# Logs of the decay in two rounded parts, and a new order of the stages, in a complex linear attention with two expert layers behind it

**Trace summary.** The page is one execution under the profiler, slowest core; times in us unless marked ns, Lnnn a source line. Parts: engine busy times, 40 slices in busy tenths (PEclk is TensorE's granted clock), DMA queues, the critical chain, the costliest instruction groups (busy, mean ns, idle before and its releaser), DMA issues.

```text
span 980.4 us, 21529 instructions
## 1 busy us (share of the span) xinstructions
PE 873.8 (89%) x9314; PEld 777.6 (79%) x9314; DVE 549.9 (56%) x744; ACT 469.0 (48%) x636; POOL 66.6 (7%) x85
## 2 busy tenths in 40 slices
PE   2578999989988999999459999968999999999997
PEld 1366887887878888888459999966898989898987
DVE  3689697877889669745547677522313131413231
ACT  6878667858887668531136565411212121212111
POOL 3000000000000000000022353310000000000000
PEclk9579689878888879767569999987999999999999
DMA  8213222531541350161365576312010101000000
GB/s 171 56 33 67 49 70 47 114 84 34 115 102 51 80 114 11 41 221 57 133 221 197 184 243 217 112 42 73 1 65 1 65 1 58 7 33 1 25 9 33
DMA packets 155047, 79.31 MB, mean 81 GB/s; under 512 B 128131, under 2 KB 149404, under 8 KB 154946
## 3 DMA queue, kind: packets, MB, share of 16 engines
q1 hardware_dynamic: 152898, 72.39, 26.8%
q0 software_dynamic: 2048, 5.46, 1.6%
HBM read 61.36 MB, written 17.32 MB: 80 GB/s over the span
## 4 chain that ended last, share of the span: by engine, by line
PE 77%; ACT 7%; issue 6%; DVE 5%; DMA 4%; SPq 0%; POOL 0%; POOLq 0%; ACTq 0%; DVEq 0%
PE bank L591 8%; PE scores L575 8%; PE sums_bank L575 8%; PE bank L575 7%; PE bank L514 7%; PE bank L385 5%; PE bank L384 5%; PE bank L331 5%; PE bank L399 3%; DMA arena<-x_rows,arena 3%; PE sums_bank L312 3%; PE bank L422 3%; PE scores L367 2%; PE sums_bank L323 2%; PE sums_bank L298 2%
## 5 line engine op out<-in xcount | busy, mean ns | idle before, releaser
L1016 DVE TENSOR_TENSOR arena<-arena 96x512 f32<-96x512 f32 (+1 forms) x96 | 98.4, 1083 | 6.3 <-PE bank L385 2.5
L886 ACT ACTIVATE ffn_h_high<-arena 128x512 fp32r<-128x512 f32 x36 | 22.8, 632 | 154.6 <-DVE arena L1320 154.6
L385 PE MATMUL bank<-arena 128*128 128x48 f32 x384 | 87.7, 330 | 0.0
L708 ACT ACTIVATE arena<-bank 96x512 f32<-96x512 f32 x96 | 53.8, 587 | 64.6 <-PE bank L331 64.6
L384 PE MATMUL bank<-arena 96*128 96x48 f32 x320 | 76.3, 328 | 0.9 <-ACT arena L724 0.9
L331 PE MATMUL bank<-ident,arena 128*96 128x128 f32 x384 | 67.7, 328 | 9.4 <-DVE arena L981 8.7
L385 PEld LDWEIGHTS bank<-arena 128*128 128x128 f32 x384 | 74.5, 249 | 0.0
L358 PE MATMUL scores<-arena 96*32 96x32 f32 x1536 | 59.3, 206 | 11.3 <-issue 7.9
L331 PEld LDWEIGHTS bank<-ident,arena 128*96 128x96 f32 x384 | 55.0, 163 | 18.1 <-DVE arena L981 10.3
L1317 DVE TENSOR_TENSOR arena<-bank,arena 128x512 f32<-128x512 f32 x18 | 12.5, 692 | 98.1 <-PE bank L575 98.1
L384 PEld LDWEIGHTS bank<-arena 96*128 96x128 f32 x320 | 64.6, 250 | 1.0 <-issue 1.0
(11 more groups left out here) (204 smaller groups left out, 2351.7 us busy)
## 6 DMA issues: line engine op xcount, KB each, us to landing
arena<-in_moe_w SPq DMA_DIRECT2D x24, 512.0 KB, 4.6
arena<-in_moe_w SPq DMA_DIRECT2D x8, 1536.0 KB, 7.5
x_rows<-arena SPq DMA_DIRECT2D x24, 192.5 KB, 2.8
arena<-in_a_re SPq DMA_DIRECT2D x24, 192.0 KB, 3.8
arena<-in_a_im SPq DMA_DIRECT2D x24, 192.0 KB, 3.8
arena<-in_q SPq DMA_DIRECT2D x24, 192.0 KB, 3.7
arena<-in_k SPq DMA_DIRECT2D x24, 192.0 KB, 3.7
arena<-in_v SPq DMA_DIRECT2D x24, 192.0 KB, 3.6
```

Of the source, the lines that this page charges most:

```text
L385: ins = pe.matmul(y, a_mats[:, hh, :], v_tok[n % 2][:, hh, :], start=(c == 0), stop=True)
L708: act.activation(dst[m % 2][0:2 * D, 4 * g4:4 * g4 + 4, :].rearrange("p a t -> p (a t)"), tr_bank[turn[kind, 4 * m + g4]][0:2 * D, :], ACT ...
L1016: return vec.tensor_tensor(dst, src, factors[m % 2][0:2 * D, :, col:col + count].unsqueeze(3).to_broadcast([2 * D, HH, count, 16]), ALU.mult)
```

**Starting point.**

| | before |
|---|---|
| median of 3 runs | 993.21 us |
| lowest, highest | 984.38, 1005.34 us |
| the profiled execution, its time | 982.17 us |
| its span | 980.4 us |
| busy: TensorE, VectorE, ScalarE, GpSimd | 873.8, 549.9, 469.0, 66.6 us |
| mean granted TensorE clock | 0.882 |
| chain that ended last: TensorE, ScalarE, issue, VectorE, DMA | 77%, 7%, 6%, 5%, 4% |
| sums in spans of the attention's steps, first and last start | 21.8, 403.2 us |

**Task.**

```python
mag = np.sqrt(a_re * a_re + a_im * a_im)
scale = np.minimum(mag, 0.999) / (mag + 1e-06)
a_re_n, a_im_n = (a_re * scale, a_im * scale)
...
for t in range(S):
    ar, ai = (a_re_n[:, :, t, :, None], a_im_n[:, :, t, :, None])
    new_re = ar * S_re - ai * S_im
    new_im = ar * S_im + ai * S_re
    kv = np.einsum('bhd,bhe->bhde', k[:, :, t], v[:, :, t])
    S_re, S_im = (new_re + kv, new_im)
    y[:, :, t] = np.einsum('bhd,bhde->bhe', q[:, :, t], S_re)
...
h = np.maximum(np.maximum(x @ w1, x @ w2), x @ w3)
return (h @ w_out).astype(np.float32)
```

**Change tried.** The logs of the decay `la` get two more forms in a rounded type (F32R): ScalarE copies the rounded high part, and GpSimd subtracts it from `la` for the low one. The sums around and behind each become two products per PSUM half (high and low) with an F32R matrix in place of one fp32 product; the sums in spans and of angles stay fp32. The lists of TensorE, ScalarE, VectorE and GpSimd for one iteration are put in a new order: queries are turned ahead of keys, the outputs' transposes move an iteration forward, both halves of the scores stand in the iteration of their step, the logs' copies move to the iteration before, and the tangent, the scaled queries and the levels of the queries move on VectorE. Some constants are built in other places of memory. The core of the diff:

```diff
@@ -98,15 +98,14 @@
                 at = self.at
                 return self.take([words]), self.rounded(name, [words], at)[:, :]
 
...
         ident = sb("ident", [P, P])
-        causal = sb("causal", [P, P])
         causal_i = sb("causal_i", [P, P], I32)
         sums = sb("sums", [P, P])
         carry = sb("carry", [P, P])
-        around = sb("around", [P, P])
-        behind = sb("behind", [P, P])
+        around = sb("around", [P, P], F32R)
+        behind = sb("behind", [P, P], F32R)
         spans = sb("spans", [P, SPANS])
         half_pi = sb("half_pi", [P, 1])
 
@@ -115,6 +114,7 @@
         square, side, length, log, root, left = (arena.take([HH, D]) for x in range(6))
         angle = length
         la = arena.take([HH, 2, D])
+        la_parts = [arena.rounded(f"la_{x}", [HH, D]) for x in ("high", "low")]
         turns = [arena.take([HH, D]) for i in range(2)]
         v_tok = [arena.take([HH, D]) for i in range(2)]
         rotation = [arena.take([2, HH, D]) for i in range(2)]
@@ -291,18 +291,20 @@
                 return tr_bank[tb]
 
             def sums_of_logs(m):
-                pe.wait_ge(la_ready, m + 1)
+                pe.wait_ge(la_low, m + 1)
                 if m > 0:
                     pe.wait_ge(turns_ready, m)
                 for b in range(2):
-                    ins = pe.matmul(sums_in[:, b, :], around[:, :], la[:, heads(b), 0, :], start=True, stop=True)
+                    for x, part in enumerate(la_parts):
+                        ins = pe.matmul(sums_in[:, b, :], around[:, :], part[:, heads(b), :], start=(x == 0), stop=(x == 1))
                 ins.then_inc(logs_summed, 1)
 
             def sums_behind(m):
                 pe.wait_ge(grown_q, m + 1)
                 pe.wait_ge(grown_k, m + 1)
                 for b in range(2):
-                    ins = pe.matmul(sums_in[:, b, :], behind[:, :], la[:, heads(b), 0, :], start=True, stop=True)
+                    for x, part in enumerate(la_parts):
+                        ins = pe.matmul(sums_in[:, b, :], behind[:, :], part[:, heads(b), :], start=(x == 0), stop=(x == 1))
                 ins.then_inc(behind_summed, 1)
 
             def sums_in_spans(m):
@@ -424,43 +426,43 @@
 
             pe.wait_ge(const_step, CONSTS)
             for i in range(-1, N + 2):
-                if i - 2 in STEPS:
-                    keys_values(i - 2, 1)
-                    turn_outputs(i - 2, 0)
-                    turn_outputs(i - 2, 1)
-                if i - 1 in STEPS:
-                    scores(i - 1, 1)
+                if i in STEPS:
+                    turn_queries(i, 0)
                 if i - 2 in STEPS:
                     gates(i - 2)
                 if i in STEPS:
-                    turn_keys(i, 0)
+                    turn_queries(i, 1)
                 if i - 1 in STEPS:
                     outputs(i - 1, 0)
                 if i in STEPS:
-                    turn_queries(i, 0)
-                    turn_queries(i, 1)
+                    turn_queries(i, 2)
+                    turn_keys(i, 0)
                 if i + 1 in STEPS:
                     sums_of_logs(i + 1)
                 if i - 1 in STEPS:
                     keys_values(i - 1, 0)
                 if i in STEPS:
-                    turn_queries(i, 2)
                     turn_queries(i, 3)
+                    turn_keys(i, 1)
                 if i + 1 in STEPS:
                     sums_behind(i + 1)
                 if i in STEPS:
-                    turn_keys(i, 1)
                     turn_keys(i, 2)
+                    turn_keys(i, 3)
                 if i + 1 in STEPS:
                     sums_in_spans(i + 1)
-                if i in STEPS:
-                    turn_keys(i, 3)
                 if i - 1 in STEPS:
                     outputs(i - 1, 1)
+                    turn_outputs(i - 1, 0)
                 if i + 1 in STEPS:
                     sums_of_angles(i + 1)
                 if i in STEPS:
                     scores(i, 0)
+                if i - 1 in STEPS:
+                    keys_values(i - 1, 1)
+                    turn_outputs(i - 1, 1)
+                if i in STEPS:
+                    scores(i, 1)
 
 
             pe.wait_ge(list_step, HOT)
@@ -654,6 +656,12 @@
                 act.wait_ge(la_ready, m + 1)
                 act.activation(la[:, :, 1, :], la[:, :, 0, :], ACT.Copy).then_inc(la_copied, 1)
 
+            def high_of_logs(m):
+                act.wait_ge(la_ready, m + 1)
+                if m > 0:
+                    act.wait_ge(behind_summed, m)
+                act.activation(la_parts[0][:, :, :], la[:, :, 0, :], ACT.Copy).then_inc(la_high, 1)
+
             def size_of_turns(m):
                 act.wait_ge(turns_ready, m + 1)
                 act.activation(root[:, :, :], turns[m % 2][:, :, :], ACT.Abs).then_inc(turns_abs, 1)
@@ -740,33 +748,35 @@
             act.wait_ge(vector_consts, VECTOR_CONSTS)
             for i in range(-1, N + 3):
                 if i - 1 in STEPS:
-                    take_queries(i - 1, 1)
+                    take_keys(i - 1, 0)
+                if i in STEPS:
+                    logs_set()
+                if i in STEPS:
+                    growth_of_keys(i)
+                    growth_of_queries(i)
+                if i - 1 in STEPS:
+                    take_queries(i - 1, 3)
+                    take_keys(i - 1, 1)
+                if i in STEPS:
+                    growth_to_end(i)
+                if i in STEPS:
+                    angles_set()
+                if i in STEPS:
+                    half_angle(i)
                 if i - 2 in STEPS:
                     take_outputs(i - 2, 0)
-                if i in STEPS:
+                if i - 1 in STEPS:
+                    take_keys(i - 1, 2)
+                if i in STEPS or i - 3 in STEPS:
                     logs_set()
                 if i in STEPS:
-                    growth_of_queries(i)
-                    growth_of_keys(i)
-                    copy_logs(i)
+                    growth_in_spans(i)
                 if i - 1 in STEPS:
-                    take_queries(i - 1, 2)
-                    take_queries(i - 1, 3)
-                if i in STEPS:
-                    growth_to_end(i)
-                if i in STEPS:
-                    angles_set()
-                if i in STEPS:
-                    half_angle(i)
-                if i - 1 in STEPS:
-                    take_keys(i - 1, 1)
-                    take_keys(i - 1, 2)
                     take_keys(i - 1, 3)
-                if i in STEPS:
-                    logs_set()
-                if i in STEPS:
-                    growth_in_spans(i)
+                if i - 3 in STEPS:
+                    gate_exp(i - 3)
                 if i - 2 in STEPS:
+                    take_turned_outputs(i - 2, 0)
                     take_outputs(i - 2, 1)
                 if i + 1 in STEPS:
                     squares(i + 1)
@@ -776,26 +786,26 @@
                     sine(i)
                     size_of_turns(i)
                     cosine(i)
-                if i - 2 in STEPS:
-                    take_turned_outputs(i - 2, 0)
-                    take_turned_outputs(i - 2, 1)
-                if i + 1 in STEPS or i - 3 in STEPS:
+                if i + 1 in STEPS:
                     logs_set()
                 if i + 1 in STEPS:
                     log_of_square(i + 1)
-                    root_of_square(i + 1)
-                if i - 3 in STEPS:
-                    gate_exp(i - 3)
+                if i - 2 in STEPS:
+                    take_turned_outputs(i - 2, 1)
                 if i + 1 in STEPS:
                     inverse_root(i + 1)
+                    root_of_square(i + 1)
                     correction(i + 1)
                 if i in STEPS:
-                    take_keys(i, 0)
+                    take_queries(i, 0)
+                    take_queries(i, 1)
                 if i + 1 in STEPS:
+                    high_of_logs(i + 1)
+                    copy_logs(i + 1)
                     log_of_divisor(i + 1)
                     inverse_divisor(i + 1)
                 if i in STEPS:
-                    take_queries(i, 0)
+                    take_queries(i, 2)
 
             def split_w1(t):
                 act.wait_ge(ex_w1_in[t % 2], 16 * KC * (t // 2 + 1))
@@ -935,6 +945,7 @@
                 if m > 0:
                     vec.wait_ge(spans_summed, m)
                     vec.wait_ge(la_copied, m)
+                    vec.wait_ge(la_low, m)
                 vec.scalar_tensor_tensor(out=la[:, :, 0, :], in0=side[:, :, :], scalar=-2.0, in1=log[:, :, :], op0=ALU.mult,
                                          op1=ALU.add).then_inc(la_ready, 1)
 
@@ -1112,35 +1123,40 @@
             vec.wait_ge(vector_consts, VECTOR_CONSTS)
             for i in range(-1, N + 3):
                 if i in STEPS:
+                    tangent(i)
+                if i - 1 in STEPS:
+                    query_levels(i - 1)
```

(85 more changed lines are left out.)

**After the run.**

| | before | after |
|---|---|---|
| median | 991.88 us (4 runs) | 1030.12 us (4 runs) |
| lowest, highest | 984.38, 1005.34 us | 1028.12, 1035.47 us |
| the profiled execution: span | 980.4 us | 1033.7 us |
| busy: TensorE, VectorE, ScalarE, GpSimd | 873.8, 549.9, 469.0, 66.6 us | 918.2, 562.4, 474.8, 93.1 us |
| mean granted TensorE clock | 0.882 | 0.838 |

What follows compares the result with a forecast made beforehand. The prediction took TensorE to bound the attention's steps, with VectorE's load capping the gain at about 3 us a step. One-pass sums (19 us) and shorter waits (6 us) took 993 to 968 us; predicted 970, range 945 to 994.

Steps and rivals of the forecast that it cites:

- TensorE sets the pace, at a low granted clock: In the attention's twelve steps of about 35 us, TensorE is busy 31.9 to 33.2 us; granted clock 0.79 to 0.84.
- the way to slower: Each attention step: TensorE waits 2.5 us for the late low part, clock falls to 0.79; 1028 us; chance of slower 0.11.
- One-pass sums save 1.6 us a step, 19 us: Sums around and behind, in each attention step: four one-pass products replace each fp32 sum, saving 1.6 us, twelve times 19 us.
- Copy and subtraction hide under the outputs: Between log and first sum: ScalarE's 0.84 us copy and GpSimd's subtraction, about twice that, run under the outputs' products.
- The new order takes 0.5 us a step out of the waits, 6 us: TensorE's waits in the attention: queries first, gates no longer right behind their transposes; may save 0.5 us a step, 6 us.

**Why the prediction was wrong.**

**The main cause.** The new order of the stages lets TensorE's clock fall from 2.4 to 1.2 GHz a second time in most steps. Over the same work, first to last spans' products of the profiled executions, it spent 222 us at the lower clock where it had spent 130; half of the 92 us, some 46 (an estimate), matches the 45.7 us by which that work took longer. From 110 to 425 us the mean granted clock went from 0.85 to 0.72 while TensorE stayed busy for 292.9 of 315 us in both kernels; the output products of the second batch took 6.47 us where they had taken 3.51, and the sums of angles some 4.4 where they had taken 2.74. With the new order alone, fp32 sums and no rounded parts, the kernel took 1029.4 us (ratio 1.0360, 1.0299 to 1.0421), the whole change 1030.1 us (1.0421, 1.0367 to 1.0474), and the kernel before 992 us.

**What in the order does it.** Before, four transposes of the keys (128 columns each) stood between two sparse stages (products of few columns), the products of the spans (29 columns) and of the second outputs (48 columns). The new order puts them ahead of both. That one move in the kernel before cost 2.7% (1017.4 us, ratio 1.0272, 1.0206 to 1.0338), with TensorE as busy as ever. Four useless transposes in the place that they left took nearly all of it back (1000.2 us, ratio 1.0039, 0.9984 to 1.0093), some 17 us by the medians and 23 by the ratios. So in the kernel before the cause is shown, for 2.7% of the 3.6% that the whole order costs. The other 0.9% is within the noise of the two ratios, and which other move would make it is open: the outputs' transposes and the scores' halves changed places as well.

In the kernel after it is shown only in part. The same useless transposes brought it from 1030.1 to 1022.4 us (1.0303, 1.0227 to 1.0379), though they held the clock in the second outputs in seven of ten steps, where it had been two. To put the keys' group back mended nothing (1036.4 us), as the clock then fell within the spans or in the group itself. With the group back and fp32 sums without parts, nine of ten second outputs ran at the full clock, but the runs (1011.6 to 1049.1 us) spread too far for a time. So the one-pass sums, or the making of their parts, seem to take part in the fall; that rests on one profiled execution of each.

Step by step:

- *TensorE sets the pace, at a low granted clock.* Right. But the prediction took the clock as a condition that a shorter list would at worst leave alone. It used it only in the way to slower, and there tied it to gaps. **This is the step that failed**: the sum put the reordering's effect on the clock at nothing, and the clock fell, from 0.85 to 0.72, a second time in most steps, without a gap ahead of that fall.
- *One-pass sums save 1.6 us a step, 19 us.* The products got shorter, 1.28 and 0.76 us for 2.08 and 1.29, so 1.3 us in the steps read. The price was 0.7 us for each four; the sum behind came near it, the sum around ran at the lower clock. The time did not follow. In the new order the kernel took 1030.1 us, and 1037.2 with fp32 sums put back and all else kept; the intervals of the two ratios overlap (1.0421 and 1.0441), so no saving is shown. With the engine lists in the old order the one-pass products with their rounded parts were slower, 1002.9 us and 1.0079 (1.0028 to 1.0129), at a clock of 0.80 instead of 0.85. What was saved was given back; the clock is where the trace shows it.
- *Copy and subtraction hide under the outputs.* Mostly right: making the parts cost at most some 7.8 us in the new order with fp32 sums (1037.2 less 1029.4; the intervals overlap). GpSimd's subtraction takes 2.0 us in the median, estimated at 1.7, and TensorE is never seen waiting for it once the pipeline is full; its only such waits are at the start.
- *The new order takes 0.5 us a step out of the waits, 6 us.* Wrong in sign. The waits stayed about as they were (TensorE idle 41.6 us before and 45.3 after, first to last spans' products), and the order cost 37 us, with the clock at 0.74 from 110 to 425 us instead of 0.85.
- *The way to slower: TensorE waits 2.5 us a step for the late low part, the clock drops to 0.79, 1028 us.* The time was met by chance. The wait doesn't exist, and the drop in clock was larger than said, 0.85 to 0.72.

The Trainium skill's page "TensorE: Matmul & The Clock Gate" (Part 1) says that the clock gate passes either half or all of the pulses; the trace agrees, its levels are 0.5 and 1. Its section "HAM oscillation — how this bites in real kernels" blames gaps in which TensorE idles. The first fall of a step agrees in kind: after, TensorE was busy for 0.23 of the 2.50 us up to 232.20 us, and the clock was 0.50 behind it. Here the measurement says more: the second fall comes in stretches where the profile has TensorE busy in full (6.47 of 6.47 us), and in the kernel before with the group moved ahead it went when dense products were put between the sparse ones.

**What to carry to other kernels.**

Where the granted clock is below 1 in a TensorE-bound stage, the order of TensorE's list can be part of the cost even if no wait changes: mark which stages are sparse (few columns a product) and which are dense, and treat a move that makes two sparse ones touch as a change to be measured. No run here varied the columns of a product alone, so that few columns are what matters is a reading. Before a sum is made shorter or a group of transposes is moved, look at the granted clock of the stretch behind it. Where a filler stands decides what it does: 16 dense products a step behind other dense work cost about their full price here (some 30 us), four transposes between two sparse stages gained 17 to 23 us in the kernel before and 8 in the kernel after. In a comparison of two traces, equal busy time with fewer instructions is the sign to look for.

**What was not expected of the hardware.**

TensorE's clock can fall to 1.2 GHz while it is busy without a break: second outputs busy for 6.47 of 6.47 us at a granted clock of 0.53, behind 2.71 us of spans' products, all busy, at 1.00.

GpSimd's subtraction of 768 columns took 1.8 to 3.3 us, and it is not free for VectorE. In the order of time, after:

```profile
196.08 2.62 POOL L1408 TENSOR_TENSOR la_low<-arena,la_high 128x768 fp32r<-128x768 f32 x1 [41.69 <-ACT la_high L663]
...
197.06 3.26 DVE L992 TENSOR_TENSOR arena<-arena 128x1536 f32<-128x1536 f32 x1
198.65 1.73 POOL L1414 COPY arena<-arena 96x16 f32<-96x16 f32 x1
```

VectorE's rotation, 1.75 us elsewhere, took 3.26 beside it, and GpSimd's small copy 1.73 where it takes 0.65 alone. The Trainium skill's page "SBUF — State Buffer" (section "Terms") says that VectorE and GpSimd arbitrate for a shared pair of ports, which one instruction holds to its end while the loser is blocked. These rows agree: the rotation, begun at 197.06, ends 1.6 us after the subtraction, which is nearly its own time alone, and the copy, begun at 198.65, ends with the rotation at 200.3 to 200.4. It lay off the path and was not seen to explain any of the loss.
